# Experts of a mixture: the order of splitting gathered rows and turning the middle layer, and the depth of the gather

## The chip, the cores and the metric

The kernel runs on one core of one Trainium2 chip. The metric is the device time of one execution in microseconds (us); the time of the kernel before is the median of three runs.

## The reference, cut to what matters

Three stages follow each other: a linear attention with a delta rule over 4 x 8 heads of 768 steps, a gated dense layer over all 3072 tokens (384 to 1536 to 384), and a layer of 8 experts. All is float32. Only the experts concern the change:

```python
do_compute = x @ w_skip > 0
xc = x[do_compute]
logits = xc @ w_gate
e_idx = np.argmax(logits, axis=1)
gate_w = softmax(logits)[np.arange(len(xc)), e_idx]
for e in range(8):                       # w1[e]: 384 x 1024, w2[e]: 1024 x 384
    mask = e_idx == e
    y[mask] = gate_w[mask, None] * (np.maximum(xc[mask] @ w1[e], 0.0) @ w2[e])
out[do_compute] = xc + y
```

## The kernel before, in words

Attention and the dense layer are interleaved by an order written out by hand. They leave the rows of the dense layer, each with its nine scores, in device memory (`x2_scratch`) and a first copy of the result in `out`; VectorE and GpSimd have meanwhile written a list of tokens for each expert.

Each list is cut into units of 32 rows, and four units make a quad of 128 rows, one row for each partition. Here there are 52 units in 13 quads. The unit is what TensorE works on: `first_layer` (L1212) multiplies the unit's 32 turned rows by w1, in four column groups, into PSUM; `second_layer` (L1220) multiplies the turned hidden layer by w2. The loops on TensorE run over the units of an expert and issue the first layer of a unit ahead of the second layer of the unit before. An expert's weights stand in one of three slots; SyncE loads the expert after next but one into a slot when the slot's last unit is done (L584, L585).

GpSimd (POOL) gathers a quad's rows into the buffer `xg` with an indirect DMA (`gather`, L491 to L496), copies them to `xres`, which keeps the rows of all quads for the residual (`keep_rows`, L502), and scatters each finished quad from the tile `yv` (seen as `sig`) to `out` (L522). VectorE (DVE) splits `xg` into the ring `ring`, one slot for each of the quad's units: four 32 x 96 transposes for one slot (`split`, L804). It turns each unit's hidden layer (`turn_hidden`, L810, tile `hT`, seen as `tt`), and at the end of a quad it scales and adds the residual (L841). ScalarE copies a ring slot to `xuT` (L943), applies the ReLU (L946), and copies the second layer's result to `yb` (L969).

Every engine has its own instruction queue, worked off in order; semaphores alone tie the queues together. Those that the change touches: `x_in` (a gather has landed), `x_kept` (copied to `xres`), `ring_ready` (a slot is split), `xu_ready` (a slot has been read), `ey_done` (a second layer is done), `ht_ready` (a hidden layer is turned), `scattered`. In the loop of the kernel before, DVE's step 0 of a quad waits for `x_in` and splits slots 0 and 1 of the next quad; step 1 splits slots 2 and 3; each step then waits for `ey_done` and turns. `xg` is the one buffer for gathered rows: the gather of the quad after goes out when all four slots are split and the copy to `xres` is done.

Of the kernel before, what the change touches and what calls it, by code (L numbers as in the profile page):

```python
# [18 lines left out]
P = 128  # L19
C = 64  # L20
H2 = C // 2
# [127 lines left out]
def build(nc, kq_d, kr_d, kn_d, v_d, beta_d, wg_d, wv_d, wo_d, ws_d, wgt_d, w1_d, w2_d, wo_t_d, out):  # L149
    Q = kq_d.shape[0]  # L150
    D = v_d.shape[3]
    DM, F = wg_d.shape
    E = wgt_d.shape[1]
    FE = w1_d.shape[3]
    CT = JU * C
    N = Q * CT
    KT = DM // P
    NF = F // P
    FT = FE // P
    TT = CT // P  # L160
    NT = N // P
    R1 = E + 1
    assert kq_d.shape[1:] == (P, JU, G2, HH, 2, C) and v_d.shape == (Q, P, NS, D)
    assert HH * CG * G2 * D == DM and D <= GP and NS <= H2 and KT == 3 and Q % 2 == 0 and JS == PAIRS + 1

    XW = DM + R1
    x2_d = nc.dram_tensor("x2_scratch", (N + 1, XW), F32, kind="Internal").ap()


    NU = N // H2  # L170
    LISTS = E * N + P * H2
    lists_d = nc.dram_tensor("lists", (LISTS, 1), I32, kind="Internal").ap()
    MAXU = NU + 2 * E
    MAXQ = MAXU // 4
    assert MAXU % 4 == 0 and MAXU <= P and MAXQ + 2 <= H2
    WS = 3
    SLOT = KT * FE + FT * DM

    with ExitStack() as whole:
        def keep(name, shape, dt=F32):  # L180
            return whole.enter_context(nc.sbuf_tensor(name, shape, dt))

        ident = keep("ident", [P, P])
        counts = keep("counts", [P, NT + 1, E])
        arena = keep("arena", [P, WS, SLOT])
        w1 = arena[:, :, 0:KT * FE].rearrange("p s (a f) -> p s a f", a=KT)
        w2 = arena[:, :, KT * FE:SLOT].rearrange("p s (a f) -> p s a f", a=FT)
        w_in_e = [whole.enter_context(nc.semaphore(f"ew_in{i}")) for i in range(WS)]

        program(nc, whole, locals())  # L190


def program(nc, ctx, g_):
# [7 lines left out]
    def sb(name, shape, dt=F32):  # L201
        return ctx.enter_context(nc.sbuf_tensor(name, shape, dt))
# [4 lines left out]
    def sem(name):  # L207
        return ctx.enter_context(nc.semaphore(name))
# [12 lines left out]
    shared = sb("shared", [P, 2 * KT * F + 2 * NS * D + NS * C])  # L221
# [1 line left out]
    wv = shared[:, KT * F:2 * KT * F].rearrange("p (a f) -> p a f", a=KT)  # L223
    vr = shared[:, 2 * KT * F:2 * KT * F + 2 * NS * D].rearrange("p (b w) -> p b w", b=2)
    y1 = shared[:, 2 * KT * F + 2 * NS * D:].rearrange("p (n t) -> p n t", n=NS)
    xres = shared[:, 0:(MAXQ + 1) * XW].rearrange("p (m w) -> p m w", m=MAXQ + 1)

    kq = carve(0, 2 * JU * G2 * HH * 2 * C).rearrange("p (b j g h a t) -> p b j g h a t", b=2, j=JU, g=G2, h=HH, a=2)
    KW = NS * D + GP - D
# [70 lines left out]
    xg = sb("xg", [P, XW])  # L300
# [5 lines left out]

    FQ, DQ = g_["FE"] // 4, DM // 4
    ring = sb("ring", [P, 4, KT * H2])
    xuT = sb("xuT", [P, KT * H2])
    hr = sig[:, 1, 0:FQ]  # L310
    hT = tt[:].rearrange("p n t -> p (n t)")[:, 0:FQ]
# [42 lines left out]
    rows_ready = sem("rows_ready"); bounds_ready = sem("bounds_ready"); idf_ready = sem("idf_ready")  # L354
    ids_turned = sem("ids_turned")
    gate_step = sem("gate_step"); max_ready = sem("max_ready"); sum_ready = sem("sum_ready")
    idx_ready = sem("idx_ready"); x_in = sem("xg_in"); x_kept = sem("x_kept"); ring_ready = sem("ring_ready")
    xu_ready = sem("xu_ready"); h_done = sem("h_done"); h_act = sem("h_act"); ht_ready = sem("ht_ready")
    ey_done = sem("ey_done"); ey_left = sem("ey_left"); ey_used = sem("ey_used"); scattered = sem("scattered")

# [41 lines left out]
    def count_of_quads(eng):  # L402
        return eng.value_load(quads[0:1, 0:1], min_val=E // 2, max_val=MAXQ)
# [4 lines left out]
    def _(pool):  # L408
# [77 lines left out]
        def copied():  # L486
            pool.wait_ge(idx_ready, copies)
            pool.reg_add(copies, copies, 1)

        def gather(t):  # L490
            nc.gpsimd.tensor_copy(idx_g[:], ids[:, bass.ds(t, 1)]).then_inc(idx_ready, 1)  # L491
            copied()
            if isinstance(t, int) and t == 0:
                for part in range(TT):
                    pool.wait_ge(x2_saved[part], 16 * Q)
            nc.gpsimd.indirect_dma_start(  # L496
                xg[:, :], None, x2_d[:, :], bass.IndirectOffsetOnAxis(ap=idx_g[:, 0:1], axis=0),
                bounds_check=last_free, oob_is_err=False).then_inc(x_in, 16)

        def keep_rows(t, nth):  # L500
            pool.wait_ge(x_in, 16 * nth)
            nc.gpsimd.tensor_copy(xres[:, bass.ds(t, 1), :].rearrange("p o d -> p (o d)"), xg[:]).then_inc(x_kept, 1)  # L502

        gather(0)
        keep_rows(0, 1)
        pool.wait_ge(ring_ready, 4)
        pool.wait_ge(x_kept, 1)
        gather(1)
        for t in range(TT):
            pool.wait_ge(out_saved[t], 16 * Q)  # L510
        pool.wait_ge(bounds_ready, 1)
        n = count_of_quads(pool)
        with pool.Fori(0, n) as j:
            keep_rows(j + 1, j + 2)
            pool.wait_ge(ring_ready, 4 * j + 8)
            pool.wait_ge(x_kept, j + 2)
            gather(j + 2)
            pool.wait_ge(scattered, 16 * j + 16)
            nc.gpsimd.tensor_copy(idx_s[:], ids[:, bass.ds(j, 1)]).then_inc(idx_ready, 1)
            pool.wait_ge(ey_used, j + 2)  # L520
            copied()
            nc.gpsimd.indirect_dma_start(  # L522
                out[:, :], bass.IndirectOffsetOnAxis(ap=idx_s[:, 0:1], axis=0), yv, None,
                bounds_check=last_token, oob_is_err=False).then_inc(scattered, 16)
        pool.wait_ge(scattered, 16 * n + 16)
        pool.wait_ge(x_in, 16 * n + 32)

    @block.sync
    def _(sp):
# [58 lines left out]
    def _(dve):  # L588
# [211 lines left out]
        def split(s):  # L800

            own_rows = slice(H2 * s, H2 * (s + 1))
            for k in range(4):
                last = nc.vector.transpose(ring[H2 * k:H2 * (k + 1), s, :], xg[own_rows, DQ * k:DQ * (k + 1)])  # L804
            last.then_inc(ring_ready, 1)

        def turn_hidden(nth):

            dve.wait_ge(h_act, nth)
            nc.vector.transpose(hT, hr).then_inc(ht_ready, 1)  # L810

        dve.wait_ge(x_in, 16)
        for s in range(4):
            split(s)
        turn_hidden(1)
        dve.wait_ge(bounds_ready, 1)
        n = count_of_quads(dve)
        with dve.Fori(0, n) as j:
            mine_j = xres[:, bass.ds(j, 1), :].rearrange("p o d -> p (o d)")
            for s in range(4):  # L820
                if s == 0:
                    dve.wait_ge(x_in, 16 * j + 32)
                if s < 2:
                    for other in (2 * s, 2 * s + 1):
                        dve.wait_ge(xu_ready, 4 * j + other + 1)
                        split(other)
                dve.wait_ge(ey_done, 4 * j + s + 1)
                turn_hidden(4 * j + s + 2)
                if s == 1:
                    dve.wait_ge(x_kept, j + 1)  # L830
                    nc.vector.tensor_reduce(nmax[:], mine_j[:, DM + 1:XW], axis=AX.X, op=ALU.max, negate=True)\
                        .then_inc(max_ready, 1)
                elif s == 2:
                    dve.wait_ge(sum_ready, j + 1)
                    nc.vector.tensor_scalar(gate[:], esum[:], EPS_SUM, None, ALU.add).then_inc(gate_step, 1)
                    dve.wait_ge(gate_step, 2 * j + 1)
                    nc.vector.reciprocal(gate[:], gate[:]).then_inc(gate_step, 1)
            dve.wait_ge(ey_left, 4 * j + 5)
            dve.wait_ge(scattered, 16 * j + 16)
            dve.wait_ge(gate_step, 2 * j + 2)  # L840
            nc.vector.scalar_tensor_tensor(  # L841
                out=yv, in0=yb[:], scalar=gate[:, 0:1], in1=mine_j[:, 0:DM], op0=ALU.mult, op1=ALU.add)\
                .then_inc(ey_used, 1)
# [459 lines left out]
```

## Time and profile before

| | before |
|---|---|
| median of 3 runs | 939.75 us (937.69 to 940.2) |
| the profiled execution | 938.62 us |
| its span | 936.6 us, granted clock 0.993 |
| PE busy | 893.2 us (95%) |
| DVE busy | 507.8 us (54%) |
| ACT (ScalarE) busy | 222.5 us (24%) |
| POOL (GpSimd) busy | 102.4 us (11%) |
| chain that ended last, PE's share | 87% |
| 15 gathers, issue to landing, median | 3.2 us |
| 13 scatters, issue to landing, median | 2.7 us |

The span reaches from the first to the last instruction; the execution's time contains it and about 2 us around it. "Granted clock" is TensorE's clock as a share of its full 2.4 GHz. An average over the span says little here, because the first 750 us are attention and dense layer; the experts take from about 754 us to the end.

### The profile page before, as it was taken

How to read it: one execution, taken by the hardware profiler on the slowest of the kernel's cores; microseconds unless marked ns; L12 is line 12 of the kernel's file. 1: busy time of each engine (PE TensorE's matmuls, PEld its weight loads, DVE VectorE, ACT ScalarE, POOL GpSimd, SP SyncE). 2: the span in 40 equal slices, each digit the busy share in tenths (PEclk: the TensorE clock that was granted, in tenths of full speed). 3: DMA queues.
4: the chain of work that ended last, by engine and by line, in shares of the span. 5: the costliest groups of instructions: out<-in, count | busy, mean ns of one | idle time of the engine just before them, and what ended most of it. 6: DMA issues, size and time to landing. Idle time of an engine off the chain costs nothing.

```text
span 936.6 us, 30462 instructions
## 1 busy us (share of the span) xinstructions
PE 893.2 (95%) x13544; PEld 585.5 (63%) x13544; DVE 507.8 (54%) x1286; ACT 222.5 (24%) x586; POOL 102.4 (11%) x133
## 2 busy tenths in 40 slices
PE   5989999999999999999999999999999979999894
PEld 4965665665666566566666665666555556666663
DVE  8968754867567757635762676211011335555453
ACT  3121211120121121112111210211011025555453
POOL 2010100011010110001010101000100212222221
PEclk9999999999999999999999999999999999999998
DMA  9930004003100500060015000100750113453410
GB/s 351 350 118 3 28 20 152 27 3 112 59 29 1 178 20 1 1 196 3 1 21 176 3 1 19 36 1 1 228 228 0 35 36 146 158 205 158 168 32 26
DMA packets 20575, 78.00 MB, mean 83 GB/s; under 512 B 3752, under 2 KB 11589, under 8 KB 17536
## 3 DMA queue, kind: packets, MB, share of 16 engines
q1 hardware_dynamic: 10896, 61.46, 18.1%
q10 hardware_dynamic: 6912, 9.55, 2.9%
q0 software_dynamic: 2672, 5.55, 2.0%
q8 instruction: 81, 1.33, 0.6%
q14 instruction: 14, 0.11, 0.0%
HBM read 64.49 MB, written 12.23 MB: 82 GB/s over the span
## 4 chain that ended last, share of the span: by engine, by line
PE 87%; DVE 4%; DMA 4%; issue 2%; ACT 1%; POOL 1%; SPq 0%; DVEq 0%; ACTq 0%; POOLq 0%
PE ps L1170 21%; PE ps L1157 20%; PE ps L1146 20%; PE ps L1220 5%; PE ps L1212 4%; DVE ring L804 3%; PE ps L995 3%; PE ps L1058 2%; DMA xg<-x_scratch,idx_g 2%; PE ps L1111 2%; DMA prod<-in_turned_moe_w_out 1%; PE ps L1072 1%; PE ps L1040 1%; PE ps L1028 1%; PE ps L1087 1%
## 5 line engine op out<-in xcount | busy, mean ns | idle before, releaser
L1146 PE MATMUL ps<-xT,shared 128*128 128x384 f32 x576 | 203.9, 490 | 0.7 <-ACT xT L911 0.7
L1157 PE MATMUL ps<-xT,shared 128*128 128x384 f32 x576 | 204.5, 491 | 0.0
L1170 PE MATMUL ps<-wo,prod 128*128 128x393 f32 x576 | 199.8, 498 | 0.0
L728 DVE TENSOR_TENSOR prod<-sig,ps 128x384 f32<-128x384 f32 x96 | 53.2, 554 | 238.3 <-PE ps L1157 237.8
L1170 PEld LDWEIGHTS ps<-wo,prod 128*128 128x128 f32 x576 | 106.7, 190 | 74.4 <-issue 0.6
L1146 PEld LDWEIGHTS ps<-xT,shared 128*128 128x128 f32 x576 | 107.4, 190 | 72.1 <-issue 0.8
L1157 PEld LDWEIGHTS ps<-xT,shared 128*128 128x128 f32 x576 | 107.0, 190 | 70.2
L916 ACT ACTIVATE sig<-ps 128x384 f32<-128x384 f32 x96 | 47.2, 491 | 279.4 <-PE ps L1146 279.4
L1220 PE MATMUL ps<-arena,tt 128*32 128x96 f32 x3328 | 80.3, 249 | 11.5 <-DVE tt L810 10.1
L1220 PEld LDWEIGHTS ps<-arena,tt 128*32 128x32 f32 x3328 | 71.6, 111 | 26.9 <-DVE tt L810 21.0
L1212 PE MATMUL ps<-arena,xuT 128*32 128x256 f32 x1248 | 80.3, 389 | 5.6 <-ACT xuT L943 2.6
L675 DVE TENSOR_TENSOR arena<-arena 128x30 f32<-128x30 f32 (+14 forms) x240 | 79.8, 332 | 8.2
L673 DVE TENSOR_TENSOR arena<-arena 128x30 f32<-128x30 f32 (+14 forms) x240 | 79.3, 330 | 6.4
L804 DVE STREAM_TRANSPOSE ring<-xg 32x96 f32<-32x96 f32 x224 | 60.3, 269 | 16.5 <-DMA xg<-x_scratch,idx_g 13.0
L465 POOL DMA_INDIRECT lists<-token,slot x24 | 23.9, 998 | 371.7 <-DVE slot L768 316.1
L436 POOL TENSOR_TENSOR length<-sq,half 128x24 f32<-128x24 f32 x7 | 29.3, 4183 | 313.6 <-DVE sq L626 313.6
L969 ACT ACTIVATE yb<-ps 32x96 f32<-32x96 f32 x208 | 50.3, 242 | 38.3 <-PE ps L1220 36.5
L1212 PEld LDWEIGHTS ps<-arena,xuT 128*32 128x32 f32 x1248 | 38.1, 111 | 30.9 <-issue 10.4
L810 DVE STREAM_TRANSPOSE tt<-sig 128x256 f32<-128x256 f32 x53 | 23.6, 446 | 53.2 <-PE ps L1220 52.4
L924 ACT ACTIVATE x<-ps 128x393 f32<-128x393 f32 x24 | 12.0, 499 | 151.5 <-PE ps L1170 151.5
L995 PE MATMUL ps<-arena 48*64 48x64 f32 x1536 | 31.6, 244 | 6.4 <-DMA arena<-in_kq 6.2
L995 PEld LDWEIGHTS ps<-arena 48*64 48x64 f32 x1536 | 29.2, 155 | 13.3 <-DMA arena<-in_kq 6.7
(172 smaller groups left out, 691.5 us busy)
## 6 DMA issues: line engine op xcount, KB each, us to landing
arena<-in_moe_w SPq DMA_DIRECT2D x16, 1536.0 KB, 11.0
arena<-in_kq SPq DMA_DIRECT2D x7, 1536.0 KB, 9.4
x_scratch<-x ACTq DMA_DIRECT2D x24, 196.5 KB, 4.7
arena<-in_kn SPq DMA_DIRECT2D x8, 576.0 KB, 3.9
shared<-in_v SPq DMA_DIRECT2D x8, 576.0 KB, 11.4
arena<-in_kr SPq DMA_DIRECT2D x8, 576.0 KB, 6.4
out<-x ACTq DMA_DIRECT2D x24, 192.0 KB, 4.7
prod<-in_turned_moe_w_out SPq DMA_DIRECT2D x1, 2304.0 KB, 13.0
```

The lines of the kernel that those rows point to most:

```text
L673: link(nc.vector.tensor_tensor(tv, xl[:, u + 1:H2, u:u + 1].to_broadcast([P, rows, u]), xl[:, u:u + 1, 0:u].to_broadcast([P, rows, u]), AL ...
L675: link(nc.vector.tensor_tensor(xl[:, u + 1:H2, 0:u], xl[:, u + 1:H2, 0:u], tv, ALU.add))
L728: nc.vector.tensor_tensor(prod[:, f, :], sig[:, f % 2, :], ps_m[3 - f % 2][:, 0:CT], ALU.mult)\
L804: last = nc.vector.transpose(ring[H2 * k:H2 * (k + 1), s, :], xg[own_rows, DQ * k:DQ * (k + 1)])
L916: nc.scalar.activation(sig[:, f % 2, :], ps_m[f % 2][:, 0:CT], ACT.Sigmoid).then_inc(sig_ready, 1)
L969: last = nc.scalar.activation(yb[H2 * s:H2 * (s + 1), DQ * k:DQ * (k + 1)], ps_y[H2 * k:H2 * (k + 1), 0:DQ], ACT.Copy)
L995: last = nc.tensor.matmul(banks[rows(to), c, n * C:(n + 1) * C], kq[part, q % 2, 2 * i + j, g, h, 0, :], kq[part, q % 2, 2 * i + j, g, h, ...
L1146: last = nc.tensor.matmul(ps_m[f % 2][:, 0:CT], wg[:, a, f * P:(f + 1) * P], xT[:, a, :], start=(a == 0), stop=(a == KT - 1))
L1157: last = nc.tensor.matmul(ps_m[3 - f % 2][:, 0:CT], wv[:, a, f * P:(f + 1) * P], xT[:, a, :], start=(a == 0), stop=(a == KT - 1))
L1170: last = nc.tensor.matmul(ps_m[t][:, 0:XW], prod[:, a, t * P:(t + 1) * P], wo[:, a, :], start=(a == 0), stop=(a == NF - 1))
L1212: last = nc.tensor.matmul(ps_h[H2 * k:H2 * (k + 1), :], xuT[:, a * H2:(a + 1) * H2], w1[:, ws, a, k * FQ:(k + 1) * FQ], start=(a == 0), st ...
L1220: last = nc.tensor.matmul(ps_y[H2 * k:H2 * (k + 1), 0:DQ], hT[:, f * H2:(f + 1) * H2], w2[:, ws, f, k * DQ:(k + 1) * DQ], start=(f == 0), ...
```

## The change

A buffer `xk` of one quad's 384 columns is added. `keep_rows` now makes two copies of gathered rows, one to `xres` and one to `xk`, and tells DVE by a new semaphore `xk_ready`; `split` reads `xk` instead of `xg`. So `xg` is free as soon as the two copies are made, and the gather runs one quad further ahead: before the loop quads 0, 1 and 2 are gathered, in turn j of the loop quad j + 3 instead of j + 2. The copies of turn j are for quad j + 2 instead of j + 1, and wait until all slots of quad j + 1 are split (`ring_ready`), since that frees `xk`. In DVE's loop every step first waits for `ey_done` and turns the hidden layer, and then splits one slot, its own; before the loop slots 0 and 1 are split, then the first hidden layer is turned, then slots 2 and 3.

```diff
-        def keep_rows(t, nth):
+        def keep_rows(t, nth, first=False):
             pool.wait_ge(x_in, 16 * nth)
+            if first:
+                nc.gpsimd.tensor_copy(xk[:], xg[:, 0:DM]).then_inc(xk_ready, 1)
             nc.gpsimd.tensor_copy(xres[:, bass.ds(t, 1), :].rearrange("p o d -> p (o d)"), xg[:]).then_inc(x_kept, 1)
+            if not first:
+                nc.gpsimd.tensor_copy(xk[:], xg[:, 0:DM]).then_inc(xk_ready, 1)
+            pool.wait_ge(xk_ready, nth)
+            pool.wait_ge(x_kept, nth)
 
         gather(0)
-        keep_rows(0, 1)
+        keep_rows(0, 1, True)
+        gather(1)
         pool.wait_ge(ring_ready, 4)
-        pool.wait_ge(x_kept, 1)
-        gather(1)
+        keep_rows(1, 2)
+        gather(2)
...
         with pool.Fori(0, n) as j:
-            keep_rows(j + 1, j + 2)
             pool.wait_ge(ring_ready, 4 * j + 8)
-            pool.wait_ge(x_kept, j + 2)
-            gather(j + 2)
+            keep_rows(j + 2, j + 3)
+            gather(j + 3)
             pool.wait_ge(scattered, 16 * j + 16)
...
-                last = nc.vector.transpose(ring[H2 * k:H2 * (k + 1), s, :], xg[own_rows, DQ * k:DQ * (k + 1)])
+                last = nc.vector.transpose(ring[H2 * k:H2 * (k + 1), s, :], xk[own_rows, DQ * k:DQ * (k + 1)])
...
-        dve.wait_ge(x_in, 16)
-        for s in range(4):
-            split(s)
+        dve.wait_ge(xk_ready, 1)
+        split(0)
+        split(1)
         turn_hidden(1)
+        split(2)
+        split(3)
...
             for s in range(4):
-                if s == 0:
-                    dve.wait_ge(x_in, 16 * j + 32)
-                if s < 2:
-                    for other in (2 * s, 2 * s + 1):
-                        dve.wait_ge(xu_ready, 4 * j + other + 1)
-                        split(other)
                 dve.wait_ge(ey_done, 4 * j + s + 1)
                 turn_hidden(4 * j + s + 2)
+                if s == 0:
+                    dve.wait_ge(xk_ready, j + 2)
+                dve.wait_ge(xu_ready, 4 * j + s + 1)
+                split(s)
```

How the instructions stand on DVE from the loop's first row to the turn of step 0, before. `ISA` and `REGISTER_ALU` rows hold waits and register arithmetic; `xg_in` is the semaphore `x_in`, `tt<-sig` is the turn, `ring<-xg` the split.

```order
L825 ISA [waits xg_in]
L804 STREAM_TRANSPOSE ring<-xg 32x96 [waits xu_ready]
L804 STREAM_TRANSPOSE ring<-xg 32x96 x3
L825 REGISTER_ALU
L804 STREAM_TRANSPOSE ring<-xg 32x96 [waits xu_ready]
L804 STREAM_TRANSPOSE ring<-xg 32x96 x3
L810 STREAM_TRANSPOSE tt<-sig 128x256 [waits h_act,ey_done]
```

The beginning of the loop on DVE in the changed kernel, to the turn of step 1; the line numbers are its own (L818 is the turn, L812 the split).

```order
L817 REGISTER_ALU [waits ey_done]
L818 STREAM_TRANSPOSE tt<-sig 128x256 [waits h_act]
L834 REGISTER_ALU
L812 STREAM_TRANSPOSE ring<-xk 32x96 [waits xu_ready,xk_ready]
L812 STREAM_TRANSPOSE ring<-xk 32x96 x3
L817 REGISTER_ALU [waits ey_done]
L818 STREAM_TRANSPOSE tt<-sig 128x256 [waits h_act]
```

The turn of step 0 stood behind eight transposes and the wait for the landing, and stands now ahead of the first four, with the wait for `xk_ready` behind it; four transposes stand between one turn and the next.

POOL's loop before, from the wait for the landing to the last waits of the scatter (`shared` is `xres`, `sig` is `yv`):

```order
L502 ISA [waits xg_in]
L502 COPY shared<-xg 128x393
L515 ISA
L491 ISA [waits x_kept,ring_ready]
L491 COPY idx_g<-ids 128x1
L488 REGISTER_ALU [waits idx_ready]
L496 DMA xg<-x_scratch,idx_g 128x393
L518 ISA
L519 REGISTER_ALU [waits scattered]
L519 COPY idx_s<-ids 128x1
L488 REGISTER_ALU [waits idx_ready,ey_used]
```

POOL's loop in the changed kernel:

```order
L503 ISA [waits ring_ready]
L506 ISA [waits xg_in]
L506 COPY shared<-xg 128x393
L508 COPY xk<-xg 128x384
L492 ISA [waits x_kept,xk_ready]
L492 COPY idx_g<-ids 128x1
L489 REGISTER_ALU [waits idx_ready]
L497 DMA xg<-x_scratch,idx_g 128x393
L526 ISA
L527 REGISTER_ALU [waits scattered]
L527 COPY idx_s<-ids 128x1
L489 REGISTER_ALU [waits idx_ready,ey_used]
```

The wait for the split stands now ahead of the copies instead of behind the one copy, a second copy is added, and between the copies and the scatter stands the gather as before.

## Rows read from the trace of the kernel before

**Rows 1.** Waits of PE, 764 to 930 us: total us, times, longest

```profile
PE ps L1220 <- DVE tt L810: 10.1, 11, 2.3
```

**Rows 2.** Time line of PE, 764 to 927: start, duration, engine, line, operation, idle before

```profile
766.22 1.49 PE L1220 MATMUL ps<-arena,tt 128*32 128x96 f32 x64
...
771.47 1.53 PE L1220 MATMUL ps<-arena,tt 128*32 128x96 f32 x64 [2.26 <-DVE tt L810]
...
803.74 1.51 PE L1220 MATMUL ps<-arena,tt 128*32 128x96 f32 x64
...
807.19 1.53 PE L1220 MATMUL ps<-arena,tt 128*32 128x96 f32 x64 [0.51 <-DVE tt L810]
...
809.97 1.53 PE L1220 MATMUL ps<-arena,tt 128*32 128x96 f32 x64
...
813.13 1.51 PE L1220 MATMUL ps<-arena,tt 128*32 128x96 f32 x64
...
881.96 2.74 PE L1220 MATMUL ps<-arena,tt 128*32 128x96 f32 x64 [2.31 <-DVE tt L810]
...
886.26 1.50 PE L1220 MATMUL ps<-arena,tt 128*32 128x96 f32 x64
...
924.63 1.53 PE L1220 MATMUL ps<-arena,tt 128*32 128x96 f32 x64 [1.18 <-ACT yb L969]
```

**Rows 3.** Windows: stretch, busy us by engine, granted clock, DMA share, GB/s

```profile
764.00:766.00 2.00, 2.00 (x23) 0.86 (x22) 0.89 (x3) 0.00 (x0) 0.71 (x2) 0.50 0.04 8
...
883.00:886.00 3.00, 3.00 (x64) 2.37 (x60) 1.63 (x7) 0.97 (x4) 0.85 (x2) 0.59 0.00 0
```

**Rows 4.** Time line of DVE, 800 to 813 us

```profile
802.65 0.45 DVE L810 STREAM_TRANSPOSE tt<-sig 128x256 f32<-128x256 f32 x1 [2.16 <-PE ps L1220]
803.87 0.62 DVE L841 SCALAR_TENSOR_TENSOR sig<-yb,gate,shared 128x384 f32<-128x384 f32 x1 [0.77 <-ACT yb L969]
804.40 2.26 DVE L804 STREAM_TRANSPOSE ring<-xg 32x96 f32<-32x96 f32 x8
806.69 0.45 DVE L810 STREAM_TRANSPOSE tt<-sig 128x256 f32<-128x256 f32 x1
807.17 2.27 DVE L804 STREAM_TRANSPOSE ring<-xg 32x96 f32<-32x96 f32 x8
```

**Rows 5.** Line L502, all copies: duration ns min/median/max, first and last start

```profile
L502 POOL COPY shared<-xg x14: 516/528/530, 759.9 to 918.3; 128x393 f32 x13, 128x393 f32<-128x393 f32 x1
```

**Rows 6.** Time line of POOL, 800 to 815 us

```profile
809.59 0.18 POOL L491 COPY idx_g<-ids 128x1 int32 x1 [2.69 <-DVE ring L804]
810.56 1.04 POOL L496 DMA_INDIRECT xg<-x_scratch,idx_g  x1 [0.79 <-POOL idx_g L491]
```

**Rows 7.** Line L436, POOL's power operation: duration ns min/median/max

```profile
L436 POOL TENSOR_TENSOR length<-sq,half x7: 4155/4190/4201, 51.8 to 521.1; 128x24 f32<-128x24 f32 x7
```

**Rows 8.** Lines L496 (gather), then L522 (scatter), all of each: issue to landing

```profile
DMA to landing us min/median/max: 3.1/3.2/8.0
...
DMA to landing us min/median/max: 2.6/2.7/8.2
```

**Rows 9.** SyncE's time line: last expert load; then line L585, landings of all five

```profile
869.31 0.33 SPq L584 DMA_DIRECT2D arena<-in_moe_w  x1
...
DMA to landing us min/median/max: 9.9/11.3/12.0
```

**Rows 10.** Time lines of DVE and of POOL, the first gathered rows

```profile
759.89 4.57 DVE L804 STREAM_TRANSPOSE ring<-xg 32x96 f32<-32x96 f32 x16 [6.13 <-DMA xg<-x_scratch,idx_g]
...
759.92 0.52 POOL L502 COPY shared<-xg 128x393 f32<-128x393 f32 x1 [2.10 <-DMA xg<-x_scratch,idx_g]
```

**Rows 11.** Time lines of DVE and of POOL, the last quad

```profile
926.31 0.45 DVE L810 STREAM_TRANSPOSE tt<-sig 128x256 f32<-128x256 f32 x1 [2.14 <-PE ps L1220]
927.52 0.62 DVE L841 SCALAR_TENSOR_TENSOR sig<-yb,gate,shared 128x384 f32<-128x384 f32 x1 [0.77 <-ACT yb L969]
...
928.97 1.05 POOL L522 DMA_INDIRECT out<-sig,idx_s  x1 [5.25 <-DVE sig L841]
```

More of the change, by code:

```diff
@@ L174, in build @@
     MAXQ = MAXU // 4
-    assert MAXU % 4 == 0 and MAXU <= P and MAXQ + 2 <= H2
+    assert MAXU % 4 == 0 and MAXU <= P and MAXQ + 3 <= H2
     WS = 3
@@ L225, in program @@
     y1 = shared[:, 2 * KT * F + 2 * NS * D:].rearrange("p (n t) -> p n t", n=NS)
-    xres = shared[:, 0:(MAXQ + 1) * XW].rearrange("p (m w) -> p m w", m=MAXQ + 1)
+    xres = shared[:, 0:(MAXQ + 2) * XW].rearrange("p (m w) -> p m w", m=MAXQ + 2)
     kq = carve(0, 2 * JU * G2 * HH * 2 * C).rearrange("p (b j g h a t) -> p b j g h a t", b=2, j=JU, g=G2, h=HH, a=2)
@@ L308, in program @@
     ring = sb("ring", [P, 4, KT * H2])
+    xk = sb("xk", [P, DM])
     xuT = sb("xuT", [P, KT * H2])
@@ L356, in program @@
     gate_step = sem("gate_step"); max_ready = sem("max_ready"); sum_ready = sem("sum_ready")
-    idx_ready = sem("idx_ready"); x_in = sem("xg_in"); x_kept = sem("x_kept"); ring_ready = sem("ring_ready")
+    idx_ready = sem("idx_ready"); x_in = sem("xg_in"); x_kept = sem("x_kept"); xk_ready = sem("xk_ready"); ring_ready = sem("ring_ready")
     xu_ready = sem("xu_ready"); h_done = sem("h_done"); h_act = sem("h_act"); ht_ready = sem("ht_ready")
@@ L525, in _ @@
         pool.wait_ge(scattered, 16 * n + 16)
-        pool.wait_ge(x_in, 16 * n + 32)
+        pool.wait_ge(x_in, 16 * n + 48)
     @block.sync
```

## The prediction

> **What bounds the kernel now.** I read the page's engine list first, then the waits of TensorE (PE) over the expert loop, 764 to 930 us, then PE's time line there, then VectorE (DVE) and GpSimd (POOL) in one clean quad. Attention and the dense layer, before 750 us, are untouched by the diff. In the loop PE is the busy engine, and the reader is to see who makes it wait: 10.1 us in 11 waits for the hidden layer's turn (line L810, tile tt) [rows 1].
>
> PE's time line [rows 2] shows where. The second layers (L1220) of the 52 units start at 766.22 (first) and 924.63 (last): 51 steps in 158.41 us. A step that waits for nothing is 809.97 - 807.19 = 2.78; 32 such steps have a mean of 2.77. A step that crosses to the next expert is 813.13 - 809.97 = 3.16; the five that start no quad have a mean of 3.17. The step into the first unit of a quad is 807.19 - 803.74 = 3.45. There are 13 of these, 49.51 us in all; the longest are 5.25 (766.22 to 771.47) and 5.47 (which ends at 881.96). The step behind that one takes 886.26 - 881.96 = 4.30, at a granted clock of 0.59, a mix of the 2.4 and the 1.2 GHz level [rows 3]: PE had just stood for 2.31 us.
>
> Why the first unit is late stands in DVE's rows [rows 4]. The scaled output (L841) starts at 803.87, eight 32-row transposes (L804, groups 0 and 1) run from 804.40 for 2.26 us, and only then comes the turn, 806.69, which PE waits for. In the 5.25 and 5.47 steps the eight transposes had themselves waited for the gathered rows.
>
> **The change, part by part.** *The turn goes ahead of the split.* Where nothing stands ahead of it on DVE, a turn begins 926.31 - 924.63 = 1.68 behind the start of a second layer [rows 2, 11]. So the turn of the quad's first unit can begin at 803.74 + 1.68 = 805.42 and end 0.45 later, 805.87; PE wants it at 803.74 + 2.77 = 806.51. The wait goes, with 0.64 to spare. What follows the turn must fit a step: four transposes are 2.26 / 2 = 1.13, with the turn 1.61 of 2.77. The fullest step is the quad's last: turn from 802.65 [rows 4], split 803.13 to 804.26, output (0.62) from 804.29 to 804.91, 0.51 before the next turn may begin. So DVE hides all of it, by 0.51 + 0.64 = 1.15 us in the worst step. The maximum that ScalarE's exponential waits for comes 1.1 later than now, still before that engine has done the next activation; I cost it at nothing.
>
> Without waits the 13 quad steps would be 11 x 2.77 + 2 x 3.17 (two of them cross experts) = 36.8. Saved: 49.5 - 36.8 = 12.7, and with the slow-clock step, 4.30 - 2.77 = 1.5, **14.2 us**. Its lower end, if only the two longest steps and the clock are mended, is 5.25 + 5.47 - 2 x 2.77 + 1.5 = 6.7.
>
> *The copy to xk.* POOL makes two copies where it made one; 393 columns took 0.516 to 0.530 in 14 cases [rows 5], so I take 0.52 for 384, the nearest row. The bounds are 0.18 (its one-column copy) [rows 6] and 4.2 (its power operation on 24 columns) [rows 7]. In the loop the copies start when DVE's fourth split is done: 804.26 + 0.15 (the lag from the eighth transpose, 807.17 + 2.27 [rows 4], to the index copy at 809.59 [rows 6]) = 804.41, and xk is ready at 805.46, before the turn ends. The split that waits for it may start up to 2 us later without reaching PE, because the next turn has that much room. So it costs nothing in the loop.
>
> *Gather one quad further ahead.* The gather now has a whole quad, over 8 us, before its rows are copied; its landings were 3.1 to 8.0 [rows 8]. The long ones no longer stand on the path. The extra gather at the end moves rows nobody uses.
>
> *The scatter.* On POOL it is now queued behind two copies, the index copy and the gather, all released at the quad's end: 805.46 + 0.1, 0.97 from index copy to gather (809.59 to 810.56) [rows 6], 1.04 for the gather, 0.20 and about 0.8 for the second index: the scatter starts at about 808.6. The next output (L841) overwrites its source and waits for it at 804.29 + 11.1 = 815.4: 6.8 us. It landed in 2.7 in the middle case, and in 8.2 at most [rows 8], beside a load of expert weights, which SyncE starts at an expert's end: five such, the last at 869.31, landing up to 12.0 later [rows 9]. Counting in units of PE's time line, the loads start at 6.5, 14.5, 19.5, 24.5 and 33.5, and last some 4.3 units (12 us); the scatters start at 5.8, 9.8, 13.8 and so on. Two fall badly, 25.8 and 33.8: landing 8.2 later, they are 1.4 late, of which DVE's 1.15 hides most. If the gather just ahead of it in the queue delays a scatter until its load ends, it is 3 to 5 late. I take **+1.5 us** for both together, between 0.5 and 6.
>
> *Head.* The first split waited for the landing alone (759.89) beside POOL's copy (759.92, 0.52) [rows 10]; now the copy stands before it, +0.6. The clock was at the 1.2 GHz level from 764 to 766 [rows 3], behind PE's gap ahead of the first expert; a gap 0.6 longer can put more of the first layers there. If another 2 us fall at half the clock, they cost 1.0 more: +0.6 to +1.6, I take **+1.0**. The turn between splits 1 and 2, and the loop's entry, hide behind PE's first layers.
>
> *Tail.* In the last quad nothing hides POOL [rows 11]: turn 926.31, split to 927.92, output 927.95 to 928.57 (0.43 later than 927.52). POOL copies from 928.07 to 929.13, index at 929.25, gather 930.22 to 931.26, second index, scatter at 932.23 instead of 928.97: **+3.3 us**. Between 2.8 (the output sets it, and waits between are shorter) and 4.2. No row before has a POOL copy beside the two-input output operation L841. The Trainium skill, page "SBUF — State Buffer", section "Who interferes with whom", says that a VectorE instruction with two SBUF inputs and a GpSimd instruction that reads SBUF lock each other out. No row here shows it; by that rule the copies start at 928.57, and an estimate from the page is +3.8 here and nothing in the loop.
>
> Sum: -14.2 + 1.5 + 1.0 + 3.3 = -8.4. The profiled execution took 938.62 (span 936.6 and 2.0 around it): 930.2. The median of the three runs shown is 939.75, 1.1 above it, and the time to be forecast is a median: **931.3 us**.
>
> **Rivals.**
> *A: the scatter becomes the wait.* Gather and scatter share one queue; before, the gather went out in the middle of a quad and the scatter at its end. For it: a landing of 8.2 happened beside a load. Against: only two of thirteen fall into one, by the counting above. With 6 us lost rather than 1.5: 931.3 + 4.5 = 935.8. The page "DMA: Bandwidth & Descriptors" of the Trainium skill, section "Two DMAs through the same engine are not ordered", says that descriptors of one queue start in order; the trace before has no two of these close enough to show it, and by that rule A's price applies.
> *B: POOL's handover becomes the bound, slower.* Each quad's first split now waits for two POOL copies, and a late split holds the next turn, which is behind it on DVE. The slack is 2.0, so it decides from copies of 1.05 + 2.0 = 3.1 us for both; to come out slower than before they must eat 8.4 + 2.8 us in 13 quads, 0.86 each, so 3.9 together. If one of them took 4.2, both take 4.7, 1.65 beyond the slack, 21 in 13 quads: 952. For it: POOL has operations that slow [rows 7]. Against: all 14 copies of these rows, the one beside DVE's transposes in the head too [rows 10], took the same [rows 5].
> *C: the change doesn't free the turn.* If the quad step is long for another reason (ScalarE's copies, the loop's branch), only the 6.7 is saved: 931.3 + 7.5 = 938.8, no change that can be told. Against: the turn at 806.69 follows the eighth transpose, 804.40 + 2.26, by 0.03 [rows 4], and PE the turn by 0.05.
>
> **How the numbers follow.** My forecast 0.79, A 0.11, B 0.04, C 0.06. The forecast's own range is 928.5 (no scatter late, 0.6 head, 2.8 tail, and the best runs) to 934; with A, 928.0 to 936.5, which leaves B and C outside. A measurement of this kernel tells 0.3%, 2.8 us: faster means under 936.9. The forecast and A lie there, C within 0.3%, B beyond: faster 0.90, same 0.06, slower 0.04.
>
> **What would show it.** PE's wait for tt gone or under 2 us in all; quad-start steps at 2.77; turns at 1.68 behind each second layer's start, with four transposes behind; xk copies of 0.52 ending before the turn. Scatters at 4.9 behind a quad's second-layer start, and DVE waiting for one in two quads at most. In the tail an output about 0.4 and a scatter about 3.3 later from the last second layer. Wrong would be: PE waiting for tt at each quad still, with DVE idle ahead of L841 for a scatter or ahead of the first split for POOL; or a PE step over 2.8 with no wait.

## The result, and the profile after

The changed kernel takes 928.33 us (median of 4 runs, 927.83 to 930.25), the kernel before 938.84 (median of 4). The ratio is 0.9888, with a 95% interval of 0.9865 to 0.991: 10.5 us less. The forecast was 931.3, in a range of 928.0 to 936.5; without rival A, its own range was 928.5 to 934, and the median lies 0.2 below that.

The two profiled executions, stage by stage (us; the stages are cut at POOL's first gather, the first and the last second layer, and the last scatter):

| stage | before | after | change | forecast |
|---|---|---|---|---|
| start to the first gather's issue | 756.78 | 755.46 | -1.3 | 0 |
| to the first second layer (head) | 9.44 | 8.83 | -0.6 | +1.0 |
| to the last second layer (loop) | 158.41 | 146.41 | -12.0 | -12.7 |
| to the last scatter (tail) | 4.34 | 8.00 | +3.7 | +3.3 |
| to the end of the span | 7.63 | 7.70 | +0.1 | 0 |
| span | 936.6 | 926.4 | -10.2 | -8.4 |

The waits of PE over the expert loop in the changed kernel (the first layer is now L1220, the second L1228); the row that answers to [rows 1], 10.1 us for the turn, is gone. Of the 2.5 us for `yb`, 1.2 stand ahead of the last second layer, as in [rows 2]; the other 1.3 are told below, with the late scatters:

```profile
PE ps L1228 <- ACT yb L977: 2.5, 3, 1.2
PE ps L1220 <- issue: 2.3, 7, 0.4
```

PE's time line over the beginning of a quad. The row at 789.76 is the second layer of the unit that used to wait. (The forecast calls it the quad's first unit. Counted from the first second layer as 0 it is number 9, so the second of its quad; DVE's step 0 turns it. The rows and differences are the same.)

```profile
786.96 1.51 PE L1228 MATMUL ps<-arena,tt 128*32 128x96 f32 x64
...
789.76 1.53 PE L1228 MATMUL ps<-arena,tt 128*32 128x96 f32 x64
...
792.62 1.51 PE L1228 MATMUL ps<-arena,tt 128*32 128x96 f32 x64
...
795.37 1.51 PE L1228 MATMUL ps<-arena,tt 128*32 128x96 f32 x64
...
798.17 1.51 PE L1228 MATMUL ps<-arena,tt 128*32 128x96 f32 x64
```

Its step, from 786.96, is 2.80, and the next are 2.86, 2.75 and 2.80, where that step in [rows 2] was 3.45. What DVE does there, from the last turn of the quad before:

```profile
785.86 0.45 DVE L818 STREAM_TRANSPOSE tt<-sig 128x256 f32<-128x256 f32 x1 [1.17 <-PE ps L1228]
786.33 1.13 DVE L812 STREAM_TRANSPOSE ring<-xk 32x96 f32<-32x96 f32 x4
787.49 0.62 DVE L849 SCALAR_TENSOR_TENSOR sig<-yb,gate,shared 128x384 f32<-128x384 f32 x1
788.62 0.45 DVE L818 STREAM_TRANSPOSE tt<-sig 128x256 f32<-128x256 f32 x1 [0.51 <-PE ps L1228]
788.99 1.09 DVE L812 STREAM_TRANSPOSE ring<-xk 32x96 f32<-32x96 f32 x4
```

This is the order that was forecast: turn, four transposes (1.13), output, next turn. The turn at 788.62 comes 1.66 behind its second layer's start (786.96; 1.68 was taken), and DVE had stood idle for 0.51 ahead of it, the 0.51 that the forecast left. POOL in the same quad, copies, gather and scatter (L506 is the copy to xres, L508 to xk, L497 the gather, L530 the scatter):

```profile
787.74 0.75 POOL L506 COPY shared<-xg 128x393 f32 x1 [5.97 <-DVE ring L812]
788.43 0.50 POOL L508 COPY xk<-xg 128x384 f32<-128x384 f32 x1
789.09 0.19 POOL L492 COPY idx_g<-ids 128x1 int32 x1 [0.16 <-POOL xk L508]
790.07 1.04 POOL L497 DMA_INDIRECT xg<-x_scratch,idx_g  x1 [0.79 <-POOL idx_g L492]
791.11 0.20 POOL L527 COPY idx_s<-ids 128x1 int32 x1
792.20 1.05 POOL L530 DMA_INDIRECT out<-sig,idx_s  x1 [0.89 <-POOL idx_s L527]
```

The first copy takes 0.75, not 0.53 [rows 5]; both end at 788.93, before the turn does. The scatter starts 4.71 behind the output (792.20 - 787.49), where 4.3 was taken.

Two of these steps are still long, 3.87 (PE, 843.70 to 847.57) and 3.51, into units 29 and 37, behind the two scatters that the counting of loads had named, 25.8 and 33.8:

```profile
840.95 1.51 PE L1228 MATMUL ps<-arena,tt 128*32 128x96 f32 x64
...
843.70 1.51 PE L1228 MATMUL ps<-arena,tt 128*32 128x96 f32 x64
...
847.57 1.53 PE L1228 MATMUL ps<-arena,tt 128*32 128x96 f32 x64 [0.93 <-ACT yb L977]
```

DVE's output waits there for the scatter of the quad before, which was issued at 837.48 and took 8.1:

```profile
845.77 0.62 DVE L849 SCALAR_TENSOR_TENSOR sig<-yb,gate,shared 128x384 f32<-128x384 f32 x1 [1.56 <-DMA out<-sig,idx_s]
846.31 0.44 DVE L818 STREAM_TRANSPOSE tt<-sig 128x256 f32<-128x256 f32 x1
```

PE does not wait for that turn, which ends at 846.75, but for ScalarE's copy of the layer before into `yb`. The output reads `yb`, and the first copy of the next quad may not overwrite it before that:

```profile
846.42 1.00 ACT L977 ACTIVATE yb<-ps 32x96 f32<-32x96 f32 x4 [1.70 <-DVE sig L849]
```

PE's next second layer needs the bank that this copy empties. So of DVE's wait of 1.56 PE loses 3.87 - 2.78 = 1.09, and 0.47 is hidden; in the other late quad the wait is 1.17, PE loses 0.73, and 0.44 is hidden.

POOL in the same stretch, that scatter and the copy of the next quad:

```profile
837.48 1.05 POOL L530 DMA_INDIRECT out<-sig,idx_s  x1 [0.89 <-POOL idx_s L527]
844.49 0.52 POOL L506 COPY shared<-xg 128x393 f32 x1 [5.96 <-DVE ring L812]
```

This copy takes 0.52. It ran before the late output, not beside it. That is the case in the two late quads; in the other eleven of the loop the copy runs beside the output and takes 0.74 or 0.75. In the run with the deeper gather alone (below) no copy of the loop runs beside the output, and all thirteen take 0.51 or 0.52. So the 0.23 belongs to running beside L849, whose two large inputs, `yb` and the kept rows, both stand in SBUF. L849 itself takes the 0.62 that it took before [rows 4].

The tail on DVE and then on POOL, behind the last second layer at 910.70, which answer to [rows 11]:

```profile
912.38 0.45 DVE L818 STREAM_TRANSPOSE tt<-sig 128x256 f32<-128x256 f32 x1 [0.75 <-PE ps L1228]
912.86 1.13 DVE L812 STREAM_TRANSPOSE ring<-xk 32x96 f32<-32x96 f32 x4
914.01 0.62 DVE L849 SCALAR_TENSOR_TENSOR sig<-yb,gate,shared 128x384 f32<-128x384 f32 x1
```

```profile
914.26 0.75 POOL L506 COPY shared<-xg 128x393 f32 x1 [5.72 <-DVE ring L812]
914.95 0.50 POOL L508 COPY xk<-xg 128x384 f32<-128x384 f32 x1
915.61 0.19 POOL L492 COPY idx_g<-ids 128x1 int32 x1 [0.16 <-POOL xk L508]
916.59 1.03 POOL L497 DMA_INDIRECT xg<-x_scratch,idx_g  x1 [0.79 <-POOL idx_g L492]
917.61 0.20 POOL L527 COPY idx_s<-ids 128x1 int32 x1
918.70 1.05 POOL L530 DMA_INDIRECT out<-sig,idx_s  x1 [0.89 <-POOL idx_s L527]
```

The output starts 3.31 behind the second layer (2.89 before), the scatter 8.00 (4.34 before).

### The profile page after: what moved, and what is told of

Same layout as the page of the kernel before. It is cut to its first block, busy times and chain, and to the rows that moved or that the text cites. A ratio compares the mean times of both kernels' runs of the same rounds, so it can differ in the third digit from the quotient of the medians.

```text
span 926.4 us, 30457 instructions
## 1 busy us (share of the span) xinstructions
PE 888.9 (96%) x13544; PEld 586.2 (63%) x13544; DVE 510.6 (55%) x1286; ACT 222.1 (24%) x586; POOL 113.4 (12%) x151
## 4 chain that ended last, share of the span: by engine, by line
PE 90%; DMA 4%; POOL 1%; DVE 1%; issue 1%; ACT 0%; SPq 0%; POOLq 0%; DVEq 0%; ACTq 0%
PE ps L1178 21%; PE ps L1165 21%; PE ps L1154 21%; PE ps L1220 6%; PE ps L1228 6%; PE ps L1003 3%; PE ps L1066 2%; DMA out<-sig,idx_s 2%; PE ps L1119 2%; DMA prod<-in_turned_moe_w_out 1%; PE ps L1080 1%; PE ps L1048 1%; PE ps L1036 1%; PE ps L1095 1%; PE ps L1108 1%
## 5 line engine op out<-in xcount | busy, mean ns | idle before, releaser
L1220 PE MATMUL ps<-arena,xuT 128*32 128x256 f32 x1248 | 78.7, 383 | 6.4 <-ACT xuT L951 3.4
L1228 PE MATMUL ps<-arena,tt 128*32 128x96 f32 x3328 | 79.4, 246 | 2.5 <-ACT yb L977 2.5
L1228 PEld LDWEIGHTS ps<-arena,tt 128*32 128x32 f32 x3328 | 72.1, 110 | 14.5 <-issue 9.2
L812 DVE STREAM_TRANSPOSE ring<-xk 32x96 f32<-32x96 f32 x224 | 60.1, 268 | 10.8 <-POOL xk L505 6.9
L1220 PEld LDWEIGHTS ps<-arena,xuT 128*32 128x32 f32 x1248 | 38.3, 109 | 30.1 <-issue 10.5
L818 DVE STREAM_TRANSPOSE tt<-sig 128x256 f32<-128x256 f32 x53 | 23.6, 445 | 50.3 <-PE ps L1228 48.8
L1003 PEld LDWEIGHTS ps<-arena 48*64 48x64 f32 x1536 | 29.2, 155 | 13.9 <-DMA arena<-in_kq 7.4
```

The costliest lines, as they stand in the source:

```text
L1003: last = nc.tensor.matmul(banks[rows(to), c, n * C:(n + 1) * C], kq[part, q % 2, 2 * i + j, g, h, 0, :], kq[part, q % 2, 2 * i + j, g, h, ...
L1220: last = nc.tensor.matmul(ps_h[H2 * k:H2 * (k + 1), :], xuT[:, a * H2:(a + 1) * H2], w1[:, ws, a, k * FQ:(k + 1) * FQ], start=(a == 0), st ...
L1228: last = nc.tensor.matmul(ps_y[H2 * k:H2 * (k + 1), 0:DQ], hT[:, f * H2:(f + 1) * H2], w2[:, ws, f, k * DQ:(k + 1) * DQ], start=(f == 0), ...
```

## The experiments

Each kernel was timed against the kernel before on the same chip (medians of before there: 939.35 in the first four runs, 938.99 in the last three). The stages of all profiled executions, and the granted clock at the head:

| kernel | median, us | head | loop | tail | clock at the head |
|---|---|---|---|---|---|
| before | 938.84 | 9.44 | 158.41 | 4.34 | falls to 0.50 |
| changed | 928.33 | 8.83 | 146.41 | 8.00 | 1.00 |
| changed, again | 929.11 | 10.05 | 146.71 | 8.00 | falls to 0.50 |
| order only | 961.99 | 9.44 | 181.57 | 6.88 | falls to 0.50 |
| ahead only | 931.81 | 9.97 | 151.68 | 4.34 | falls to 0.50 |
| scatter first | 926.24 | 8.76 | 144.72 | 5.58 | 1.00 |
| tail only | 925.99 | 10.06 | 146.25 | 4.76 | falls to 0.50 |
| all three edits | 922.24 | 8.25 | 144.57 | 4.76 | 1.00 |
| the same, 17 dummies | 921.90 | 8.28 | 144.49 | 4.76 | 1.00 |

### The order alone

```diff
...
             for s in range(4):
-                if s == 0:
-                    dve.wait_ge(x_in, 16 * j + 32)
-                if s < 2:
-                    for other in (2 * s, 2 * s + 1):
-                        dve.wait_ge(xu_ready, 4 * j + other + 1)
-                        split(other)
                 dve.wait_ge(ey_done, 4 * j + s + 1)
                 turn_hidden(4 * j + s + 2)
+                if s == 0:
+                    dve.wait_ge(x_in, 16 * j + 32)
+                dve.wait_ge(xu_ready, 4 * j + s + 1)
+                split(s)
```

> The kernel before with the new order on VectorE alone: the turn first, then one group split per step, straight from xg; no xk, the gather as deep as before. Theory (both halves of the change are needed): the gather can go out only when the fourth split is done, at the quad's end, and lands 4.1 us later (0.97 index, 3.1 landing); the first split waits for it and holds the next turn about 1 us beyond what TensorE leaves, in each of 12 quads, and 3 to 5 us in the two or three that meet a load of weights; the last scatter comes 2.2 us later. 942 to 952 us, slower than before. Rival (the order alone is the gain): 929 to 931 us, no wait of TensorE for the turn.

Measured: 961.99 us, ratio to before 1.0238 (1.0206 to 1.0269). The rival is out, and the theory's sign and place hold: in all 13 quads the first split waits for the gather's landing, and PE for the turn behind it.

```profile
DVE ring L804 <- DMA xg<-x_scratch,idx_g: 52.6, 13, 8.3
PE ps L1220 <- DVE tt L810: 25.1, 13, 5.9
```

But the price is 10 us above the expected range. Behind the long waits PE runs on at a lower clock. Its time line behind one of them:

```profile
840.67 1.50 PE L1212 MATMUL ps<-arena,xuT 128*32 128x256 f32 x24
847.21 2.77 PE L1220 MATMUL ps<-arena,tt 128*32 128x96 f32 x64 [5.04 <-DVE tt L810]
849.74 1.95 PE L1212 MATMUL ps<-arena,xuT 128*32 128x256 f32 x24
```

The second layer behind a stand of 5.04 took 2.77, the first layer behind it 1.95, where 1.53 and 1.50 are usual. The granted clock is 0.57 from 847 to 849 us and 0.58 from 849 to 851, a mix of the 2.4 and the 1.2 GHz level, and 1.00 ahead of the stand and again from 851. The loop is 181.57 - 144.6 = 37 longer than the loop without waits measured below; 25 of it are the waits, and no run of its own splits up the other 12. The granted clock averaged 0.97, 0.88, 0.92 and 1.00 over 764 to 800, 800 to 850, 850 to 900 and 900 to 948 us. An estimate from these numbers is that the clock cost at most 0.03 x 36 + 0.12 x 50 + 0.08 x 50 = 11 us, as if PE had worked all the time, so it can be most of the 12, which is not shown.

### The deeper gather alone

```diff
...
             for s in range(4):
-                dve.wait_ge(ey_done, 4 * j + s + 1)
-                turn_hidden(4 * j + s + 2)
                 if s == 0:
                     dve.wait_ge(xk_ready, j + 2)
-                dve.wait_ge(xu_ready, 4 * j + s + 1)
-                split(s)
+                if s < 2:
+                    for other in (2 * s, 2 * s + 1):
+                        dve.wait_ge(xu_ready, 4 * j + other + 1)
+                        split(other)
+                dve.wait_ge(ey_done, 4 * j + s + 1)
+                turn_hidden(4 * j + s + 2)
```

> The changed kernel with the old order on VectorE: xk and the deeper gather stay, but slots 0 and 1 are split ahead of the first turn of a quad, 2 and 3 ahead of the second. Theory: the step into a quad's first unit stays at about 3.45 us, 13 x 0.67 = 8.7 us of the 14.2 are not saved; the waits for a gather and the slow-clock step behind one go; the copies and the gather move to the middle of the quad, so no output waits for a scatter and the tail is that of before: 932.5 to 934.5 us. Rival (the depth is the gain, the order does nothing): 929 us or less.

Measured: 931.81 us, ratio to before 0.9929 (0.9903 to 0.9955); 0.7 below the expected range, and above the rival's 929. One step of each quad stays long, as in PE's rows here, 783.46 - 780.68 = 2.78 against 780.68 - 777.23 = 3.45:

```profile
777.23 1.51 PE L1228 MATMUL ps<-arena,tt 128*32 128x96 f32 x64
...
780.68 1.53 PE L1228 MATMUL ps<-arena,tt 128*32 128x96 f32 x64 [0.51 <-DVE tt L818]
...
783.46 1.53 PE L1228 MATMUL ps<-arena,tt 128*32 128x96 f32 x64
```

The loop lost 6.7 of before's 158.41, the tail is that of before (4.34), no output waits for a scatter. So of the loop's 12.0 us the deeper gather alone gives 6.7, the order on top of it 5.3; the order alone costs 23. On top of the depth the order gives 5.3 in the loop and takes 3.7 back in the tail.

### The scatter ahead of the gather

```diff
...
         with pool.Fori(0, n) as j:
+            pool.wait_ge(scattered, 16 * j + 16)
+            nc.gpsimd.tensor_copy(idx_s[:], ids[:, bass.ds(j, 1)]).then_inc(idx_ready, 1)
             pool.wait_ge(ring_ready, 4 * j + 8)
             keep_rows(j + 2, j + 3)
-            gather(j + 3)
-            pool.wait_ge(scattered, 16 * j + 16)
-            nc.gpsimd.tensor_copy(idx_s[:], ids[:, bass.ds(j, 1)]).then_inc(idx_ready, 1)
             pool.wait_ge(ey_used, j + 2)
             copied()
             nc.gpsimd.indirect_dma_start(
...
+            gather(j + 3)
```

> The changed kernel with GpSimd's loop in another order: the index for the scatter is copied at the loop's start, then the two copies of rows, then the scatter, and only then the gather. Theory (the scatter queued behind the gather costs 1.8 us in two quads that meet a load of weights, and 2.7 us in the tail): both waits of the output for a scatter fall under 0.5 us, the last scatter starts about 5.3 instead of 8.0 us behind the last second layer: 4.0 to 4.5 us less than the changed kernel, 924 us. Rival 1 (the two late scatters come from the load alone, wherever they are queued): 2.7 us less, 925.6, with the waits still there. Rival 2 (the gather, now 1.5 us later, lands late in loaded quads and the wait moves to the first split): 926 to 928.

Measured: 926.24 us, ratio to before 0.9869 (0.9842 to 0.9896). In the loop the theory holds: no output waits for a scatter any more. DVE's waits are these two. The 1.8 us for xk are the wait of rival 2, behind gathers that landed up to 8.7 us after their issue, but they stay within DVE's room (PE's loop is 144.72, without a late quad):

```profile
DVE tt L818 <- PE ps L1228: 48.0, 52, 1.7
DVE ring L812 <- POOL xk L508: 1.8, 3, 1.1
```

In the tail only the scatter moved about as expected, to 5.58; the time did not follow, since the last gather now goes out behind it and the end of the program waits for its landing:

```profile
912.78 1.04 POOL L529 DMA_INDIRECT out<-sig,idx_s  x1 [0.83 <-POOL xk L508]
913.82 0.20 POOL L492 COPY idx_g<-ids 128x1 int32 x1
914.80 1.05 POOL L497 DMA_INDIRECT xg<-x_scratch,idx_g  x1 [0.78 <-POOL idx_g L492]
```

That gather landed 3.8 after its issue, and the span ends 5.0 behind the landing (914.80 + 3.8 + 5.0 = 923.6), as before it ended 5.0 behind the landing of the last scatter (928.97 + 2.6 + 5.0 = 936.6). From the last second layer to the end of the span it is 16.4 us, against 15.7 in the changed kernel. So the stages give 1.7 less in the loop and 0.7 more behind it, 1.0 in all. The medians differ by 2.1 to 2.9, instead of 4 to 4.5; the rest is not placed, and the stage before the first gather, where the two profiles differ by 1.7, is spread (below). The expectation had overlooked that the end waits for that gather too.

### The last turn without copies and gather

```diff
...
-        with pool.Fori(0, n) as j:
+        with pool.Fori(0, n - 1) as j:
...
+        with pool.Fori(n - 1, n) as j:
+            pool.wait_ge(scattered, 16 * j + 16)
+            nc.gpsimd.tensor_copy(idx_s[:], ids[:, bass.ds(j, 1)]).then_inc(idx_ready, 1)
+            pool.wait_ge(ey_used, j + 2)
+            copied()
+            nc.gpsimd.indirect_dma_start(
+                out[:, :], bass.IndirectOffsetOnAxis(ap=idx_s[:, 0:1], axis=0), yv, None,
+                bounds_check=last_token, oob_is_err=False).then_inc(scattered, 16)
...
-        pool.wait_ge(x_in, 16 * n + 48)
+        pool.wait_ge(x_in, 16 * n + 32)
```

> The changed kernel with GpSimd's last turn alone shortened: it makes no copies and no gather (their rows were used by nobody) and only scatters. The loop keeps its order. Theory (the copies, the gather and the second index queued ahead of the last scatter are the 3.7 us of the tail, the output's being 0.4 later stays): the last scatter starts 4.8 instead of 8.0 us behind the last second layer, and the two waits of an output for a scatter stay at some 2.7 us: 3.2 less than the changed kernel, 925.1 to 926. Rival (the end of the program waits for something else, as in the run with the scatter first, where the last gather ended last): under 1.5 us less.

Measured: 925.99 us, ratio to before 0.9857 (0.9835 to 0.988). The last scatter starts 914.61 - 909.85 = 4.76 behind the last second layer:

```profile
909.48 0.18 POOL L535 COPY idx_s<-ids 128x1 int32 x1 [1.78 <-DMA out<-sig,idx_s]
914.61 1.01 POOL L538 DMA_INDIRECT out<-sig,idx_s  x1 [4.94 <-DVE sig L857]
```

The index had been copied 5 us before. From the last second layer to the end of the span it is 12.35 us, against 15.70 in the changed kernel. The outputs still wait 2.6 us for scatters in the loop. Both halves of the theory hold: the tail's cost is the queue on POOL, 3.2 of 3.7 us, and the rest, 0.42, is the output that stands behind the last split.

### All three edits

The two before, and the first split of all from xg, so that POOL's second gather must wait for it:

```diff
...
         keep_rows(0, 1, True)
+        pool.wait_ge(ring_ready, 1)
         gather(1)
...
+        dve.wait_ge(x_in, 16)
+        split(0, xg)
         dve.wait_ge(xk_ready, 1)
-        split(0)
         split(1)
```

> The changed kernel with three edits: in the loop the scatter ahead of the gather, the last turn without copies and gather, and the first split of all straight from xg. Theory: the loop loses its two late steps (1.8 us), the tail 3.2, the head 0.6: 5.6 less than the changed kernel, 923.2, with a loop of 144.7 us from first to last second layer as in the run with the scatter first, and TensorE waiting for no turn. Rival (a gather that is 1.5 us later lands late in the loaded quads and its wait reaches TensorE): 925 to 926, with quad steps over 3.0.

Measured: 922.24 us (920.52 to 928.7 in 6 runs), ratio to before 0.983 (0.98 to 0.986). Loop 144.57, tail 4.76, head 8.25 against 8.83 at the same clock, so the hand-over through xk costs 0.58. PE waits in the loop for nothing that the change touches:

```profile
PE ps L1230 <- issue: 2.3, 7, 0.4
PE ps L1238 <- ACT yb L987: 1.2, 1, 1.2
```

### More dummy multiplications ahead of the experts

```diff
...
-WARM_GAP = 12
+WARM_GAP = 17
```

> The version before this with 17 instead of 12 dummy multiplications ahead of the experts, which fill 2.3 us of TensorE's gap of about 2.7 us there. Theory (the clock's fall at the head, which some executions have and some not, comes from that gap and costs 1.2 us): the granted clock is 1.00 from 756 to 770 us, and the median falls by 0.5 to 1.2 us against the same version with 12. Rival (the fall has another cause, or the dummies hold up the first layer): no change or slower, with a clock under 1.00 in that stretch all the same.

Measured: 921.90 us, ratio to before 0.9809 (0.9786 to 0.9833). PE's gap ahead of the first layer shrank from 2.61 to 0.95. The clock stayed at 1.00, but it had done so in the profile with 12 too, and the intervals overlap. The runs lie closer, 920.53 to 922.75 against 920.52 to 928.7, and their mean clocks are 0.995 to 0.997 against 0.989 to 0.996. That fits the theory and does not settle it.

### The changed kernel again

No edit.

> The changed kernel once more, unchanged, for its spread and for the clock at the head of the experts, which fell to half in the profile of before (762.6 to 766.2 us) and did not in that of the changed kernel. Theory (the level there differs from execution to execution): 927.8 to 930.3 us, and the clock may fall in this profile. Rival (the change keeps the clock up): 1.00 from the first layer on again, and runs within 0.5 us of each other.

Measured: 929.11 us (927.47 to 930.92 in 6 runs), ratio to before 0.9897 (0.9876 to 0.9919). The clock fell this time. The windows at the head in the first profile of the changed kernel (the third number from the end is the granted clock):

```profile
760.00:762.00 2.00, 1.20 (x24) 0.81 (x24) 1.41 (x6) 0.28 (x1) 1.02 (x1) 1.00 0.00 0
762.00:764.00 2.00, 1.34 (x28) 0.68 (x24) 0.99 (x4) 0.55 (x2) 0.00 (x0) 1.00 0.36 101
```

And in this one:

```profile
760.00:762.00 2.00, 1.35 (x24) 0.52 (x16) 0.38 (x2) 0.56 (x2) 0.37 (x1) 0.65 0.38 97
762.00:764.00 2.00, 2.00 (x24) 0.92 (x20) 1.87 (x8) 0.00 (x0) 0.00 (x0) 0.50 0.04 11
```

So the fall is not a matter of the change: it differs between executions of one kernel. With the fall the head is 10.05, without it 8.83: 1.2 us.

## Why the prediction was right, and where a size was off

1. *The turn ahead of the split saves 14.2.* Right. The loop without late scatters measured 144.5 to 144.7 in three kernels, 13.7 to 13.9 below 158.41; the steps that were long are now 2.80.
2. *Four transposes and the output fit a step, with 0.51 and 0.64 to spare.* Right: DVE stood 0.51 ahead of the next turn.
3. *The copy to xk costs nothing in the loop.* Right, though the first of the two copies takes 0.75. Rival B is out: DVE waited for xk once, 0.3 us.
4. *The scatter is late in two quads, +1.5 (0.5 to 6).* The quads were the ones named, and the size was near: the two steps are 3.87 - 2.78 and 3.51 - 2.78 too long, 1.8. The path to PE was another. The working saw a late output hold the next turn and let DVE hide 1.15 of each wait; by that, waits of 1.56 and 1.17 would have cost 0.4 in all. The late output held ScalarE's copy to `yb`, and with it PE's next second layer, and only 0.47 and 0.44 were hidden. That 1.5 came close to 1.8 is owed to the allowance that was put on top of the working, and is luck as far as this path goes. The larger price of rival A, from a scatter held up by the gather ahead of it in the queue, did not come: the two scatters took 8.1 and 7.8, no more than the 8.2 that one alone had taken [rows 8]. Only the first of them had a slow gather ahead of it (7.9); the other's landed in 3.9.
5. *Head +1.0.* The mechanism of the hand-over was right, 0.6 (10.05 against 9.44, both with a fallen clock; 8.83 against 8.25, both without). The 0.4 for the clock was the wrong size: I took the fall for a consequence of the gap that a longer gap makes worse, and it comes in some executions and not in others. In the profiled one it stayed away, -0.6 in all.
6. *Tail +3.3 (2.8 to 4.2).* Measured 3.7: 0.4 from the output, 3.2 from the queue on POOL. By the Trainium skill's "SBUF — State Buffer", section "Who interferes with whom", a VectorE instruction with two SBUF inputs contends with a GpSimd instruction that reads SBUF, which was weighed with an estimate of +3.8. The runs agree with it in kind, since a copy that starts 0.25 into L849 takes 0.75 instead of 0.52; the price is 0.23, about half of the 0.5 that the estimate added.
7. *Sum.* -8.4 was forecast between the profiled executions, -10.2 came: 1.6 more from the head, 1.3 from before the first gather, where both kernels hold the same instructions, less 0.7 in the loop and 0.4 in the tail. The first gather's issue stood between 753.5 and 756.8 in the nine profiles, so this 1.3 is spread and no effect. The median lies 931.3 - 928.33 = 3.0 below the forecast: 2.0 in the profiled execution (928.17 against 930.2), and 0.9 because the median was taken 1.1 above that execution and lay 0.2 above. The loop and the tail, which carry the forecast, came within 0.7 and 0.4; the head and the start shortened this execution by chance. The repeat, with the clock fallen in its profile, took 929.11.

Rival C is out as well: with the turn in front, the quad steps are as short as the others.

## What to carry to other kernels

In an engine's queue put the instruction that the bottleneck waits for ahead of work that is due later, but look first at what the later work frees: here the order alone cost 23 us, because it moved the gather to the end of the quad, and paid only with a second buffer. An indirect transfer that has a whole turn of the loop to land mattered little here (gathers that landed after up to 7.9 us made DVE wait 0.3 us in all), but each one moved to the same moment queues on the issuing engine, and the last turn of the loop shows that queue in full; peel it. Ask also through which buffers a late instruction reaches the bottleneck: the late output came through `yb`, where the forecast had looked at DVE's queue alone. After a change like this look at what the end of the program waits for: unused transfers count there.

## What the runs showed of the hardware that was not expected

- TensorE's granted clock fell to the 1.2 GHz level behind the same stretch in some executions and not in others. In the eight profiles with 12 dummies PE's gap ahead of the first layer was 2.59, 2.67, 3.25, 3.28 and 3.42 us where the clock fell, and 2.61, 3.35 and 3.39 where it did not. The fall is worth 1.2 us here (a head of 10.05 against 8.83).
- A POOL copy of 128 x 393 beside a VectorE operation with two SBUF inputs took 0.74 or 0.75 us instead of 0.52, in all of eleven quads; beside VectorE's transposes it took 0.51 to 0.53.
- A gather and a scatter 2.1 us apart in one queue, beside a load of weights, landed after 7.9 and 8.1 us; the second took no longer than a scatter alone beside a load (8.2). This is one pair.
